# Blocks of the turned probabilities without gaps for the first four query tiles, in attention followed by two MLPs

### What does this kernel compute?

```python
def _attn_ref(q, k, v, proj):
    ...
    scores = scale * np.matmul(q, k.transpose(0, 1, 3, 2))
    scores = np.where(mask, scores, -1000000000.0)   # mask: the 6-bit hashes of query and key are equal
    scores = scores - np.max(scores, axis=-1, keepdims=True)
    attn = np.exp(scores)
    attn = attn / (np.sum(attn, axis=-1, keepdims=True) + 1e-09)
    return np.matmul(attn, v).astype(np.float32)

def reference(**kwargs):
    ...
    x = attn_out.transpose(0, 2, 1, 3).reshape(B * S, H * D)
    x = _moe_ref(x=x, **moe_kwargs)       # g = s * relu(x @ w_in)**2 + b;  g @ w_out
    return _moe2_ref(x=x, **moe2_kwargs)  # h = x @ w_in;  g = h * clip(h + 3, 0, 6) / 6;  g @ w_out
```

### What does the change do?

The tiles `pt_hi` and `pt_lo` now hold the 24 blocks of the first four query tiles, 128 columns (512 bytes) apart. Two new tiles, `more_hi` and `more_lo`, hold the 12 blocks of the last two query tiles, 130 columns apart as before. The matmuls, their order, their shapes and all waits stay; the two memsets of the extra columns cover 12 blocks in place of 36.

```diff
@@ -106,8 +106,9 @@
         ident = sb("ident", [P, P])
-        pt_hi = sb("pt_hi", [P, QT * QT, BW], F32R)
-        pt_lo = sb("pt_lo", [P, QT * QT, BW], F32R)
+
+        pt_hi, pt_lo = sb("pt_hi", [P, QA * QT, P], F32R), sb("pt_lo", [P, QA * QT, P], F32R)
+        more_hi, more_lo = sb("more_hi", [P, (QT - QA) * QT, BW], F32R), sb("more_lo", [P, (QT - QA) * QT, BW], F32R)
@@ -208,8 +209,11 @@
-        def blocks(n):
-            return slice(n % GROUPS * 4, n % GROUPS * 4 + 4), slice(0, P)
+        def blocks(n, low):
+            at = n % GROUPS * 4
+            if at < QA * QT:
+                return (pt_lo if low else pt_hi)[:, at:at + 4]
+            return (more_lo if low else more_hi)[:, at - QA * QT:at - QA * QT + 4, 0:P]
@@ -462,8 +466,8 @@
-            g.memset(words(pt_hi[:, :, P:BW]), 1.0).then_inc(ones_done, 1)
-            g.memset(words(pt_lo[:, :, P:BW]), 0.0).then_inc(ones_done, 1)
+            g.memset(words(more_hi[:, :, P:BW]), 1.0).then_inc(ones_done, 1)
+            g.memset(words(more_lo[:, :, P:BW]), 0.0).then_inc(ones_done, 1)
@@ -555,7 +559,7 @@
-                sc.activation(pt_hi[:, *blocks(n)], turned_at(n), ACT.Copy).then_inc(pt_hi_done, 1)
+                sc.activation(blocks(n, False), turned_at(n), ACT.Copy).then_inc(pt_hi_done, 1)
@@ -693,7 +697,7 @@
-                vec.tensor_tensor(pt_lo[:, *blocks(n)], turned_at(n), words(pt_hi[:, *blocks(n)]), ALU.subtract
+                vec.tensor_tensor(blocks(n, True), turned_at(n), words(blocks(n, False)), ALU.subtract
                                   ).then_inc(pt_lo_done, 1)
@@ -877,9 +881,8 @@
-                    for n, turned in enumerate((pt_hi, pt_lo)):
-                        tiles = turned[:].rearrange("p (t j) n -> p t j n", j=QT)
-                        moving = tiles[:, QA:QT, j] if c else tiles[:, 0:QA, j, 0:P]
+                    for n, turned in enumerate((more_hi, more_lo) if c else (pt_hi, pt_lo)):
+                        moving = turned[:].rearrange("p (t j) n -> p t j n", j=QT)[:, :, j]
```

### What did one profiled run look like?

One profiled execution on the slowest core, in us unless ns is written; L12 is line 12 of the kernel. 1 busy time (PEld: TensorE's weight loads), 2 busy tenths in 40 slices (PEclk: granted clock), 3 DMA queues, 4 the chain that ended last, 5 costly groups with the idle time before them and its releaser, 6 DMA issues.

```text
span 756.0 us, 10802 instructions
## 1 busy us (share of the span) xinstructions
PE 748.1 (99%) x3760; PEld 632.9 (84%) x3760; DVE 354.4 (47%) x509; ACT 427.1 (56%) x786; POOL 417.2 (55%) x389
## 2 busy tenths in 40 slices
PE   7999999999999999999999999999999999999998
PEld 6889899898888888888888888888888888888886
DVE  7888888888884353432234323242223222232222
ACT  6878888788794444544445444454444444454443
POOL 7339768768745786454545454544444444445452
PEclk9999999999999999999999999999999999999999
DMA  6677877878742623333333323232334333343321
GB/s 170 163 176 182 205 185 179 193 181 199 189 118 71 170 99 98 97 95 102 88 107 84 111 85 110 85 112 85 107 88 140 111 99 97 97 154 96 100 70 55
DMA packets 50821, 93.61 MB, mean 124 GB/s; under 512 B 11392, under 2 KB 14416, under 8 KB 50768
## 3 DMA queue, kind: packets, MB, share of 16 engines
q1 hardware_dynamic: 50608, 92.93, 46.0%
q10 hardware_dynamic: 160, 0.01, 0.0%
HBM read 66.07 MB, written 3.24 MB: 92 GB/s over the span
## 4 chain that ended last, share of the span: by engine, by line
PE 97%; DVE 1%; ACT 0%; DMA 0%; issue 0%; POOL 0%; ACTq 0%; DVEq 0%; POOLq 0%
PE ring L900 35%; PE out_acc L883 9%; PE ring L922 9%; PE trans L922 9%; PE ring L924 8%; PE trans L863 8%; PE trans L924 8%; PE ring L851 4%; PE ring L852 4%; PE out_acc L826 2%; DVE neg_max L686 0%; DMA proj_raw<-in_proj 0%; DVE pt_lo L696 0%; DVE lo L733 0%; ACT probs L550 0%
## 5 line engine op out<-in xcount | busy, mean ns | idle before, releaser
L450 POOL TENSOR_TENSOR wo_lo<-w_raw,wo_hi 128x512 fp32r<-128x512 f32 x96 | 125.8, 1310 | 254.9 <-ACT wo_hi L586 254.8
L900 PE MATMUL ring<-x_hi,wi_hi 128*128 128x512 f32 x384 | 149.5, 389 | 0.0
L900 PE MATMUL ring<-x_lo,wi_hi 128*128 128x512 f32 x384 | 149.4, 389 | 0.0
L900 PE MATMUL ring<-x_hi,wi_lo 128*128 128x512 f32 x384 | 149.4, 389 | 0.0
L593 ACT ACTIVATE act_raw<-ring 128x512 f32<-128x512 f32 x96 | 57.4, 598 | 134.7 <-PE ring L900 134.7
L445 POOL TENSOR_TENSOR wi_lo<-w_raw,wi_hi 128x512 fp32r<-128x512 f32 x96 | 124.2, 1294 | 3.1 <-ACT wi_hi L580 3.1
L764 DVE SCALAR_TENSOR_TENSOR act_raw<-act_raw,ring 128x512 f32<-128x512 f32 x48 | 33.0, 688 | 156.3 <-ACT act_raw L593 156.3
L761 DVE SCALAR_TENSOR_TENSOR act_raw<-act_raw,s_col 128x512 f32<-128x512 f32 x48 | 44.8, 934 | 131.1 <-ACT act_raw L593 131.1
L696 DVE TENSOR_TENSOR pt_lo<-trans,pt_hi 128x512 fp32r<-128x512 f32 x144 | 94.6, 685 | 21.5 <-ACT pt_hi L558 20.1
L550 ACT ACTIVATE probs<-ring,neg_max 128x768 f32<-128x768 f32 x96 | 87.2, 909 | 20.5 <-DVE neg_max L686 18.5
L686 DVE TENSOR_REDUCE neg_max<-ring 128x1 f32<-128x768 f32 x96 | 91.3, 952 | 12.3 <-PE ring L852 10.8
(11 more groups left out here) (125 smaller groups left out, 1350.6 us busy)
## 6 DMA issues: line engine op xcount, KB each, us to landing
w_raw<-in_w_in SPq DMA_DIRECT2D x96, 256.0 KB, 2.8
w_raw<-in_w_out SPq DMA_DIRECT2D x96, 256.0 KB, 2.6
raw<-in_qk SPq DMA_DIRECT2D x16, 384.0 KB, 3.5
inv_rows<-inv_dram SPq DMA_DIRECT2D x16, 384.0 KB, 4.2
v_raw<-in_v SPq DMA_DIRECT2D x16, 192.0 KB, 4.0
x_qk<-act_hi SPq DMA_DIRECT2D x16, 192.0 KB, 4.3
y_qk<-act_hi SPq DMA_DIRECT2D x16, 192.0 KB, 4.8
y_qk<-act_lo SPq DMA_DIRECT2D x16, 192.0 KB, 5.1
```

Source lines behind the costliest of these rows:

```text
L450: g.tensor_tensor(wo_lo[u % 2][:], w_raw[:, (2 * u + 1) % RW], words(wo_hi[u % 2][:]), ALU.subtract).then_inc(wo_lo_done, 1)
L900: m = mm(hid[u % 2], a[u % 2][:, w], c[:, x], start=n == 0, stop=n == 3 * KT - 1)
```

### What were the times without the change?

| | before |
|---|---|
| time, median of 3 runs | 758.04 us (757.75 to 758.92) |
| the profiled execution, its time / its span | 757.76 us / 756.0 us |
| TensorE matmul busy | 748.1 us (99%) |
| TensorE weight load busy | 632.9 us (84%) |
| VectorE, ScalarE, GpSimd busy | 354.4, 427.1, 417.2 us |
| granted TensorE clock | full in every slice |
| chain of waits that ended last | 97% TensorE, of which the value products (L883) 9% |

### What was predicted before the run?

TensorE was taken to bound the kernel where the change acts. About half of the largest gain, 192 x 0.010 = 1.9 us, was taken: 1.0 us, giving 757.0 us, range 755.6 to 758.3.

### What happened to the run time?

New time over old: 0.9985, so close to no change.

| | before | after |
|---|---|---|
| time, median of 22 runs each | 757.98 us | 756.86 us |
| range of the runs | 757.69 to 759.02 us | 756.60 to 757.28 us |
| ratio, with its 95% interval | | 0.9985 (0.9979 to 0.9991) |
| span of the profiled execution | 756.0 us | 755.5 us |
| TensorE matmul busy in it | 748.1 us | 748.4 us |

The kernel became 1.12 us faster, 0.15%. Busy time doesn't show it: TensorE's rose by 0.3 us. Matmuls overlap in the pipeline, so a shorter distance between starts doesn't make an engine less busy that is busy all the time. Roofline apart, it is of no use for this small change either: busy time rose by 0.3 us where the kernel gained 1.12.

A forecast was written before the change was run, and what follows sets the result against it.

The forecast's parts named there:

- TensorE bounds the attention, so only the cost of its instructions moves the end: Attention part: TensorE busy 99.41 of 100 us, so only its instructions' cost or a new wait can move the end.
- The gapped blocks cost at most 0.010 us a matmul, possibly only 0.004: First value product, 192 matmuls: 1.9 us won if all 0.010 goes, 0.8 us if only the distance to fillers.
- If the four segments are what costs, nothing is won: First value product: if the cost lies in the four segments and not in where they begin, gain nothing.
- The second product doesn't change: Second value product, keeping its 130-column blocks: six matmuls of 260 columns in 0.80 us stay as they are.
- The copies may become some ns shorter: Copies of ScalarE and VectorE into the blocks: perhaps some ns shorter, off the path.
- Slower by collisions of tightly packed blocks: TensorE's reads collide with writes into neighbouring blocks: 0.005 us a matmul, +1.0 us, 759.0 us; chance of slower 0.05.
- The shorter memsets bring nothing: Smaller memsets on GpSimd at the start: they come ahead of a wait of it, so no gain.

### Why was the prediction right?

The forecast was 757.0 us, 1.0 us faster; measured were 756.86 and 1.12 us. The main cause of the gain: TensorE pays for a moving operand whose segments, of 128 float32 numbers each, begin 8 bytes past a multiple of 16 bytes. In the kernel before, half of the first value product's matmuls, those of odd key blocks, read such segments, as blocks lay 520 bytes apart. The number that shows it: with all 192 matmuls of that product reading 8 bytes late in the new kernel (and four spare columns behind the blocks), it took 759.32 us; reading 16 bytes late, 757.14 us. None, half or all of the matmuls on such places gives 756.9, 758.0 and 759.3 us, and 0.232, 0.238 and 0.243 us from start to start.

**TensorE bounds the attention, so only the cost of its instructions moves the end: right.** The mean distance between starts of the 192 matmuls fell from 0.2380 to 0.2322 us, 1.11 us in all, and the median fell by 1.12 us. No wait grew or shrank with it in the stretch between the first transpose and the last product, which went from 223.89 to 222.86 us.

**The gapped blocks cost at most 0.010 us a matmul, possibly only 0.004, by comparison with the MLP's contiguous matmuls at 0.227 us and the filler matmuls on zeros at 0.233: the bounds held, and their middle was luck.** The true term was 0.0058 us. The bounds came from matmuls that differ in more than their operand, so they couldn't place the cost. The prediction left it open whether segments or their starts were dear: its size came true, the mechanism it didn't name. A closer look at the same trace would have pointed to the starts: the two matmuls of a key block took 0.48 and 0.46 us in turn, with the parity of the block. The odd ones fell from 0.2406 to 0.2317 us, the even ones from 0.2336 to 0.2315.

**If the four segments are what costs, nothing is won: this didn't happen.** Four segments in the last head now run 0.227 us apart, the distance of the MLP's single piece.

**The second product doesn't change: right**, 0.79 us for six matmuls against 0.80, and 24.3 us for all 192 against 24.5, where other runs with the same second product had 24.3 to 24.6. But its odd key blocks too begin 8 bytes past a multiple of 16, in both kernels, and are not dearer for it: with another matmul of the product before and behind them they stood 0.1226 us apart and the even ones 0.1214 in the kernel before, 0.1217 and 0.1223 in the kernel after. By half the price of a matmul of four pieces, some 0.005 us were to be expected. So a late start alone doesn't tell the price. What would fit both products is the number of 16-byte stretches that a piece touches: 128 numbers touch 32 from a multiple of 16 bytes and 33 from 8 bytes behind one, while the second product's 130 numbers touch 33 from either. This is argued from the two traces; no run tried it, nor whether something else hides the price in matmuls of 260 columns.

**The copies may become some ns shorter: not seen.** For the blocks of the first four query tiles ScalarE's took 607 ns on average and 608 before, VectorE's 684.5 and 684.7. Writing them 8 bytes late, with the reads in place, left the kernel as fast, at 756.6 us, so nothing of the gain comes from the writers.

**Slower by collisions of tightly packed blocks: didn't happen.** With gaps put back at 544 bytes from block to block, all starts multiples of 32 bytes, the kernel took 756.96 us, no better than without gaps.

**The shorter memsets bring nothing: nothing in the traces speaks against it.** The first transpose began at 11.46 us with the long memsets and at 11.89 in the changed kernel; with the changed kernel's memsets and two small ones more, reads 16 bytes late, it began at 11.46 again. In the two profiled kernels with long memsets it began at 11.46 and 11.48 us, in the five with short ones between 11.46 and 11.97, so the same memsets came with either start.

Not settled: the old one-tile layout with 132 columns from block to block, where all starts are multiples of 16 bytes, took 757.61 us beside 757.87 of the kernel before, a ratio whose interval (0.9986 to 1.0005) holds no change. Its trace, of one of its fastest executions (757.15 us), shows 0.7 of the 1.1 us and no difference between odd and even blocks. Something smaller than the starts, some 0.002 us a matmul, is left between it and the new layout.

### What carries over to other kernels?

When TensorE is the limit, measure the distance between starts of like matmuls, not their durations or the busy share, and look for a pattern in it: here a period of two in the key block pointed to the cause before any run. Where the contiguous pieces of a moving float32 operand are multiples of 16 bytes long, start each at a multiple of 16 bytes; pieces of 130 numbers showed no gain from it. Pieces of 128 numbers needn't be packed: 8 columns of padding left the gain whole (756.96 us), 2 columns cost it; with 4 the trace kept 0.7 of the 1.1 us and the times showed nothing clear. Only lateness by 8 bytes was priced, not by 4 or 12, and not for a single piece of 512. The price is small, about 0.011 us for a matmul of four pieces (0.232 to 0.243 us), so it pays only where hundreds of them stand on the critical path.

### What did the runs show of the hardware that was not expected?

The place where ScalarE and VectorE write made no difference that the times show: copies of 128 x 512 written 8 bytes past a multiple of 16 left the kernel at 756.6 us, and took 609 ns on ScalarE against 607. It was the reader alone that paid.

Splitting an operand in four pieces showed no price where each begins at a multiple of 16 bytes: in the last head the four-piece matmuls stood 0.227 us apart, like the one-piece ones of the MLP. In the middle of the attention the same matmuls stood 0.232 us apart; what the other engines or the transfers have to do with these 0.005 us was not tried.

The second product's matmuls, of two pieces of 130 numbers, paid nothing for beginning 8 bytes past a multiple of 16 (0.1217 us against 0.1223 for those at one, in the kernel after), where pieces of 128 numbers did. That a piece pays for each 16-byte stretch it touches would explain both, and wasn't tested.
